# Where x^T comes from: transposes on TensorE, or VectorE's block transposes and a scratch in device memory

**Trace summary.** The page is one execution under the profiler, slowest core; times in us unless marked ns, Lnnn a source line. Parts: engine busy times, 40 slices in busy tenths (PEclk is TensorE's granted clock), DMA queues, the critical chain, the costliest instruction groups (busy, mean ns, idle before and its releaser), DMA issues.

```text
span 1267.0 us, 32607 instructions
## 1 busy us (share of the span) xinstructions
PE 1251.3 (99%) x13467; PEld 1104.9 (87%) x13467; DVE 978.8 (77%) x1410; ACT 655.8 (52%) x1133; POOL 6.6 (1%) x14
## 2 busy tenths in 40 slices
PE   6999999999999999999999999999999999999998
PEld 4888888888888888888888888888888888888887
DVE  8998878778877778777788777887778877777743
ACT  6554565545655446555465554555555555544553
POOL 0000000000000000000000000000000000100000
PEclk9999999999999999999999999999999999999999
DMA  9111100111011111001110111100111101110000
GB/s 307 47 45 45 37 22 33 45 45 46 14 41 37 45 46 34 24 33 45 45 45 14 38 40 45 45 25 33 33 45 45 45 14 38 39 45 14 14 14 14
DMA packets 13953, 53.31 MB, mean 42 GB/s; under 512 B 1392, under 2 KB 5232, under 8 KB 13680
## 3 DMA queue, kind: packets, MB, share of 16 engines
q1 hardware_dynamic: 13808, 51.25, 11.8%
HBM read 38.66 MB, written 12.58 MB: 40 GB/s over the span
## 4 chain that ended last, share of the span: by engine, by line
PE 98%; DVE 2%; DMA 0%; ACT 0%; issue 0%; DVEq 0%; ACTq 0%
PE ps L476 61%; PE ps L530 35%; PE ps L477 1%; PE ps L447 1%; DVE prod L769 0%; DVE attn L774 0%; DMA probs<-in_weight_gen 0%; PE ps L585 0%; DVE up_lo L847 0%; DVE probs L903 0%; DVE stat L901 0%; DVE attn L769 0%; DVE attn_main L780 0%; DVE hid_lo L805 0%; DVE out_sb L820 0%
## 5 line engine op out<-in xcount | busy, mean ns | idle before, releaser
L690 ACT ACTIVATE silu<-ps 128x512 f32<-128x512 f32 x384 | 230.1, 599 | 462.9 <-PE ps L476 461.3
L530 PE MATMUL ps<-down_w,hid_hi 64*128 64x384 f32 x3072 | 458.3, 356 | 0.0
L863 DVE TENSOR_TENSOR hid<-ps,silu 128x512 f32<-128x512 f32 x384 | 264.2, 688 | 198.9 <-PE ps L477 98.1
L530 PE MATMUL ps<-down_w,hid_lo 64*128 64x192 f32 x3072 | 389.9, 250 | 0.0
L530 PEld LDWEIGHTS ps<-down_w,hid_lo 64*128 64x128 f32 x3072 | 293.1, 187 | 10.7
L530 PEld LDWEIGHTS ps<-down_w,hid_hi 64*128 64x128 f32 x3072 | 288.4, 184 | 8.8
L805 DVE TENSOR_TENSOR hid_lo<-hid,hid_hi 128x512 fp32r<-128x512 f32 x384 | 262.3, 683 | 9.9 <-ACT hid_hi L665 9.9
L665 ACT CAST hid_hi<-hid 128x512 fp32r<-128x512 f32 x384 | 235.9, 614 | 28.1 <-PE ps L530 28.0
L769 DVE TENSOR_TENSOR prod<-slab,probs 128x768 f32<-128x768 f32 x192 | 182.8, 953 | 3.7
L774 DVE TENSOR_TENSOR attn<-attn,prod 128x768 f32<-128x768 f32 x160 | 152.3, 952 | 0.0
L476 PE MATMUL ps<-xt_hi,up_hi 64*128 64x512 f32 x384 | 150.5, 392 | 0.7 <-DVE up_lo L847 0.7
(11 more groups left out here) (92 smaller groups left out, 2654.9 us busy)
## 6 DMA issues: line engine op xcount, KB each, us to landing
slab<-in_x SPq DMA_DIRECT2D x29, 960.0 KB
out<-out_sb SPq DMA_DIRECT2D x31, 384.0 KB, 2.3
probs<-in_weight_gen SPq DMA_DIRECT2D x1, 2912.0 KB, 16.9
slab<-in_x SPq DMA_DIRECT2D x2, 840.0 KB
up_raw<-in_moe_w_gate SPq DMA_DIRECT2D x4, 288.0 KB, 9.7
down_raw<-in_moe_w_out SPq DMA_DIRECT2D x2, 576.0 KB, 7.1
up_raw<-in_moe_w_val SPq DMA_DIRECT2D x4, 192.0 KB, 10.3
slab<-in_x SPq DMA_DIRECT2D x2, 288.0 KB, 4.3
```

The costliest lines, as they stand in the source:

```text
L530: last = nc.tensor.matmul(down_ps[:, place(t), 0:width], part[rows, t * P:(t + 1) * P], down_w[rows, j, 0:width], start=enters and (j, hal ...
L690: nc.scalar.activation(silu[j % 2][:], gate_ps[bank(n, par, j, final)], ACT.Silu).then_inc(silu_done, 1)
L863: nc.vector.tensor_tensor(hid[j % RING][:], value_ps[bank(n, par, j, final)], silu[j % 2][:], ALU.mult).then_inc(hid_done, 1)
```

**Starting point.**

| what | value |
|---|---|
| median of 3 runs | 1268.7 us (1268.66 to 1270.01) |
| profiled execution, its time | 1268.78 us |
| its span | 1267.0 us |
| TensorE (PE) busy | 1251.3 us, 99% of the span |
| VectorE (DVE) busy | 978.8 us, 77% |
| ScalarE (ACT) busy | 655.8 us, 52% |
| chain that ended last | PE 98%, DVE 2% |
| granted clock of TensorE | 9 tenths or more in every slice |
| DMA | 53.31 MB, mean 42 GB/s, 13953 packets |

**Task.**

```python
w = softmax(weight_gen, axis=-1)                      # [4, 4096, 8, 7]
x_unf = windows of 7 rows of x, zero-padded in front  # x: [4, 4096, 192]
attn = einsum('bshk,bskhg->bshg', w, x_unf)           # [4, 4096, 192]
x = attn.reshape(16384, 192)
g, val = x @ w_gate, x @ w_val                        # d_ff = 1536
out = (silu(g) * val) @ w_out                         # [16384, 192], fp32
```

**Modification.** Groups 0 and 1 get x^T as before. From group 2 on, VectorE transposes the convolved group in blocks of 32 x 32 (slot 6), ScalarE rounds the high part of the result (slot 7), VectorE subtracts it (slot 7), and SyncE writes both parts into a scratch in device memory, four transfers for each part, and reads each back with five: the main channels, the two swapped halves, and the tail twice. TensorE waits for the high part's five at its first pass of slot 0 and for the low part's at the seventh pair of passes. The order of tokens in a group's columns is another, so each group's store is four transfers of 32 partitions, in pieces of 768 bytes, where it was one. The last step of the convolution becomes one instruction that writes in the order of the blocks. The last run of the group before moves from slot 1 into slot 2's up-projection, behind its first pair of passes, and the run (5, 1) of slot 8 joins (6, 0) in slot 9.

```diff
 RUNS_IN_SLOT = [
     (),
-    (((-4, 1), (-3, 0)), ((-3, 1), (-2, 0)), ((-2, 1), (-1, 0)), ((-1, 1),)),
-    (),
+    (((-4, 1), (-3, 0)), ((-3, 1), (-2, 0)), ((-2, 1), (-1, 0))),
+    (((-1, 1),),),
...
-    (((3, 1), (4, 0)), ((4, 1), (5, 0)), ((5, 1),)),
-    (((6, 0),),),
+    (((3, 1), (4, 0)), ((4, 1), (5, 0))),
+    (((5, 1), (6, 0)),),
...
             def store(g, par, shift=FIRST_GROUP):
+
                 sp.wait_ge(out_copied, g + 1)
-                sp.dma_start(out_own[:, bass.ds((g + shift) * GX, GX)], out_sb[par][:]).then_inc(out_free[par], 16)
+                for t in range(GT):
+                    rows = slice(t * BLOCK, (t + 1) * BLOCK)
+                    sp.dma_start(out_quarters[:, :, bass.ds((g + shift) * GX + t * D, D)],
+                                 out_sb[par][rows, :].rearrange("p (r d) -> p r d", d=D)).then_inc(
+                        out_free[par], 16)
+
+            def flip(g, par, turn):
...
+                for h, (ready, src) in enumerate(((turned_high, turned_hi), (turned_low, turned))):
+                    sp.wait_ge(ready, g - PE_GROUPS + 1)
+                    dst = flipped[par][h][:, :].rearrange("(b i) (r e) -> r i b e", i=BLOCK, r=QUARTERS)
+                    for r in range(QUARTERS):
+                        rows = slice(r * BLOCK, (r + 1) * BLOCK)
+                        sp.dma_start(dst[r], src[rows, :].bitcast(F32).rearrange(
+                            "p (b e) -> p b e", b=CBLOCKS)).then_inc(put[par][h], 16)
+                for h, (x_t, swap, tail) in enumerate(((xt_hi, swap_hi, tail_hi), (xt_lo, swap_lo, tail_lo))):
+                    sp.wait_ge(put[par][h], 16 * PUTS * (turn + 1))
+                    src = flipped[par][h]
+                    for dst, rows in ((x_t[par][:], slice(0, P)), (swap[par][LOWER, :], UPPER),
+                                      (swap[par][UPPER, :], LOWER), (tail[par][LOWER, :], slice(P, D)),
+                                      (tail[par][UPPER, :], slice(P, D))):
+                        sp.dma_start(dst.bitcast(F32), src[rows, :]).then_inc(got[par][h], 16)
...
+            with sp.Fori(0, (NG - 6) // 2) as it:
+                store(2 * it, 0)
+                flip(2 * it + 2, 0, it)
+                load_slab(2 * it + 4, 0)
+                store(2 * it + 1, 1)
+                flip(2 * it + 3, 1, it)
+                load_slab(2 * it + 5, 1)
...
+                elif j == 0 and n < PE_GROUPS:
+                    pe.wait_ge(x_twin, 4 * n + 2)
                 elif j == 0:
-
-                    pe.wait_ge(x_twin, 4 * n + 2)
+                    pe.wait_ge(got[par][0], 16 * GETS * (n // 2))
...
                 both(up_hi[:, 0, :], xt_hi[par], start=True)
+                for run in behind_first_pass:
+                    down(run)
                 both(up_lo[:, 0, :], xt_hi[par])
...
+                elif j == 0 and n >= PE_GROUPS:
+                    pe.wait_ge(got[par][1], 16 * GETS * (n // 2))
                 both(up_hi[:, 0, :], xt_lo[par])
...
                     for at, run in enumerate(runs):
-                        if (j, at) == (xt_slot(n), len(runs) - 1) and not final:
-
-                            pe.wait_ge(conv_steps, (n + 2) * NC)
+                        if first and (j, at) == (PE_XT_SLOT, len(runs) - 1):
+
+                            pe.wait_ge(conv_steps, 2 * NC)
                             pe.wait_ge(hid_done, slot(n, j))
-                            transposes(n + 1, 1 - par)
...
+                            transposes(1)
+                        down(run)
...
-                    if j == xt_slot(n) and not final:
-                        split_xt_hi(act, n + 1, 1 - par)
-                    if j == twin_slot(n) and not final:
-                        twin_hi(act, n + 1, 1 - par)
-                    if j == twin_slot(n) + 1 and not final:
-                        twin_lo(act, n + 1, 1 - par)
...
+                    if j == SPLIT_SLOT and not first and not final:
+
+                        act.wait_ge(x_turned, n + 2 - PE_GROUPS)
+                        nc.scalar.copy(turned_hi[:], turned[:].bitcast(F32)).then_inc(turned_high, 1)
...
+                elif not (isinstance(g, int) and g < PE_GROUPS):
...
+                    ins = nc.vector.tensor_tensor(
+                        attn_blocks, attn[:].rearrange("p (t b c) -> p t b c", t=GT, c=BLOCK),
+                        prod[k % 2][:].rearrange("p (t b c) -> p t b c", t=GT, c=BLOCK), ALU.add)
...
-                    if j == xt_slot(n) and not final:
-                        split_xt(n + 1, 1 - par)
+                    if first and j == PE_XT_SLOT:
+                        split_xt(1, 1)
+                    if j == TURN_SLOT and not first and not final:
+
+                        dve.wait_ge(conv_steps, (n + 2) * NC)
+                        nc.vector.transpose(turned[:].bitcast(F32), attn_parts[:]).then_inc(x_turned, 1)
+                    if j == SPLIT_SLOT and not first and not final:
+                        dve.wait_ge(turned_high, n + 2 - PE_GROUPS)
+                        nc.vector.tensor_tensor(turned[:], turned[:].bitcast(F32), turned_hi[:],
+                                                ALU.subtract).then_inc(turned_low, 1)
```

More of the change, by code:

```diff
@@ L67 @@
 AHEAD_SLOT = 9
-XT_SLOT = 8
-FIRST_XT_SLOT = 9
+PE_GROUPS = 2
+PE_XT_SLOT = 9
+TURN_SLOT, SPLIT_SLOT = 6, 7
 RUNS_IN_SLOT = [
     (),
-    (((-4, 1), (-3, 0)), ((-3, 1), (-2, 0)), ((-2, 1), (-1, 0)), ((-1, 1),)),
-    (),
+    (((-4, 1), (-3, 0)), ((-3, 1), (-2, 0)), ((-2, 1), (-1, 0))),
+    (((-1, 1),),),
     (((0, 0),),),
@@ L103 @@
 OUT_SLOT = 1
+LATE_RUN_SLOT = 2
 RING = 4
@@ L138 @@
 HALF = P // 2
+BLOCK = 32
+QUARTERS = P // BLOCK
+CBLOCKS = D // BLOCK
+PUTS = QUARTERS
+GETS = 5
 LAST_LOADS = 3
@@ L149, in build @@
     out_own = out.rearrange("b s d -> (b s) d") if len(out.shape) == 3 else out
-    out_own = out_own.rearrange("(p t) d -> p (t d)", t=TPP)
+    out_quarters = out_own.rearrange("(r i t) d -> i r (t d)", r=QUARTERS, t=TPP)
     ctx = ExitStack()
@@ L175, in build @@
         attn = sb("attn", [P, GX])
-        attn_main = sb("attn_main", [P, GT, P])
-        attn_tail = sb("attn_tail", [P, GT * TAIL])
+        attn_parts = sb("attn_parts", [P, GX])
+        attn_main = attn_parts[:, 0:GT * P].rearrange("p (t c) -> p t c", t=GT)
+        attn_tail = attn_parts[:, GT * P:GX]
+        attn_blocks = attn_parts[:].rearrange("p (b t c) -> p t b c", b=CBLOCKS, t=GT)
         xt_hi = [sb(f"xt_hi{i}", [P, GCOLS], F32R) for i in range(2)]
@@ L193, in build @@
         out_sb = [sb(f"out_sb{i}", [P, GX]) for i in range(2)]
+        turned = sb("turned", [P, GX], F32R)
+        turned_hi = sb("turned_hi", [P, GX], F32R)
+        flipped = [[nc.dram_tensor(f"flipped_{part}{i}", (D, GCOLS), F32) for part in ("hi", "lo")]
+                   for i in range(2)]
         ps = ctx.enter_context(nc.psum_tensor("ps", [P, 8 * 512], F32))
@@ L224, in build @@
         x_twin = sem("x_twin")
+        x_turned = sem("x_turned")
+        turned_high = sem("turned_high")
+        turned_low = sem("turned_low")
+        put = [[sem(f"put_{part}{i}") for part in ("hi", "lo")] for i in range(2)]
+        got = [[sem(f"got_{part}{i}") for part in ("hi", "lo")] for i in range(2)]
         first_swap = sem("first_swap")
@@ L263, in split_xt_hi @@
         def split_xt_hi(act, g, par):
-            main, tails = xt_tiles(g, par)
+            main, tails = xt_tiles(g)
             act.wait_ge(xt_ready, g + 1)
@@ L287, in main_columns @@
         def main_columns(tile):
-            return tile[:].rearrange("p (t v c) -> p v t c", v=2, c=HALF)
+            return tile[:].rearrange("p (v c) -> p v c", v=2)
         def tail_columns(tile, h):
-            return tile[LOWER, :].rearrange("p (u h v c) -> p v u h c", h=2, v=2, c=HALF)[:, :, :, h, :]
+            return tile[LOWER, :].rearrange("p (v w h c) -> p v w h c", v=2, h=2, c=BLOCK)[:, :, :, h, :]
         def softmax_tiles(g, count):
@@ L302, in is_first, with bank @@
             return isinstance(n, int) and n == 0
[L304 to L313, removed]
+        def bank(n, j):
+            return (j + (not is_first(n) or j > PE_XT_SLOT)) % 2
         def place(t):
@@ L320, in tiles_at, with xt_tiles @@
             return tile[:].rearrange("p (l h d) -> p h l d", l=2, h=2)
[L322 to L330, removed]
+        def xt_tiles(g):
+            pair = ps[:, 0:4 * 512].rearrange("p (b v c) -> p b v c", v=2, b=2)[:, 1 - g]
+            main = pair[:, :, 0:GT * HALF]
+            tail = pair[:, :, GT * HALF:(GT + GT // 2) * HALF].rearrange("p v (w c) -> p v w c", c=BLOCK)
             return main, (tail[LOWER], tail[UPPER])
@@ L394, in store @@
                 sp.wait_ge(out_copied, g + 1)
-                sp.dma_start(out_own[:, bass.ds((g + shift) * GX, GX)], out_sb[par][:]).then_inc(out_free[par], 16)
-            load_slab(2, 0)
[L398 to L405, removed]
@@ L406, in _ @@
-            store(NG - 5, 1)
-            load_last(NG - 1, 1)
```

(109 more changed lines are left out.)

**Outcome.** The kernel now needs 1.1% more time.

The changed kernel took 1282.2 us, median of 4 runs (1279.07 to 1286.63), against 1268.72 us (1268.66 to 1270.01): a ratio of 1.0108, with a 95% interval of 1.0096 to 1.012. It is slower by 13.5 us. Its runs lie 7.6 us apart where those of before lie 1.4 us apart.

What follows compares the result with a forecast made beforehand. TensorE, busy for 99% of the span, was taken to bound the kernel. From 1268.7 us, 12.6 off for transposes, 0 to 2 off for the moved run and 1 added for stores gave 1256.5 us, range 1252 to 1266.

Steps and rivals of the forecast that it cites:

- TensorE is the bound, and twelve transposes cost 0.42 us a group, 12.6 us in all: TensorE's stream, groups 2 to 31: without its twelve transposes each group saves 0.42 us, 30 groups 12.6 us.
- The moved run gives 0 to 2 us: Last run, moved behind slot 2's first pass: may win back a small gap of TensorE's, 0 to 2 us in all.
- The stores at the end cost 1 us: Kernel's end: four stores per half in place of one, about three more issues of 0.35 us, +1 us.
- VectorE and ScalarE do not bound: VectorE's work about even, ScalarE loses six copies and gains one; neither bounds the kernel.
- The read-back fits, narrowly: Chain through device memory at a group's start: low parts land at 637 to 640.3 us, wanted at 640.8.
- The prediction's rival: Group heads: gets land 2 us later, TensorE waits about 1.5 us in 30 groups, about 1300 us; slower: chance 0.13.

**Why the prediction was wrong.**

The prediction was 1256.5 us (1252 to 1266), faster with a chance of 0.84. Measured were 1282.2 us.

**The main cause.** The change takes what it was forecast to take off TensorE, and adds two costs that are larger: TensorE waits at the groups' starts until the low parts of x^T have come back through device memory, and ScalarE stands for 3.5 to 4.4 us behind each of the five branches back of its loop, which holds TensorE up or makes that wait longer. With TensorE's wait put off to slot 6 (its passes before that taking weights in place of x^T) and the loops of ScalarE and VectorE written out, all transfers kept, the kernel took 1256.7 us; with the wait put off alone 1269.3 us; with the loops written out alone 1275.3 us; with neither 1282.2 us. In the changed kernel's own trace nearly all of the loss shows as the wait for the low parts: the first pass on them comes 18.1 us late in sum over 30 groups, 8.6 us of it in the five groups behind the branches, where writing out the loops left 3.8 us. The two costs make up 25.5 us, and the gain is 12.1 us: 1268.8 - 12.1 + 25.5 = 1282.2.

**TensorE is the bound, and twelve transposes cost 0.42 us a group, 12.6 us in all: right.** The period of a group that waits for nothing fell from 38.73 to 38.24 us, and 0.06 us of that is the moved run's.

**The moved run gives 0 to 2 us: right.** Alone it gave 1.8 us (1267.0 us), 0.06 us a group.

**The stores at the end cost 1 us: mis-sized.** From the last group's first copy of the down banks to the end of the span lie 4.2 us in the kernel before and 6.8 us in the one with late wait and written-out loops, 2.6 us more. Eight issues in a row took 3.9 us there, not 0.35 us each. 30 x 0.49 - 2.6 is the 12.1 us of gain.

**VectorE and ScalarE do not bound: right on their work, wrong on their instructions.** VectorE's block transpose took 0.98 us and ScalarE's wide copy 0.84 us. But ScalarE's instructions were late, which the prediction put at nothing without a reason. In the kernel before, ScalarE went on 0.22 us after a branch back, and VectorE stood for 2.7 to 3.0 us after its own, which cost nothing, as TensorE was not held. In the changed kernel VectorE goes on after 0.25 us and ScalarE after 3.5 to 4.4 us. With TensorE's wait put off, such stops of 3.4 to 5.5 us, amid transfers of up to 302 GB/s, made five periods 1.3 to 3.5 us longer. With half the bytes in each get they were 3.1 to 3.6 us, and the five periods exceeded 38.24 us by only 0.7 to 1.1 us. So more bytes go with a longer stop, but most of it does not look like theirs: VectorE's 2.7 to 3.0 us fell with 8 GB/s or less on the queues. No run has the changed loops without the new transfers. Why ScalarE's loop stops and VectorE's no longer does stays open.

**The read-back fits, narrowly: the step that failed.** The prediction put the last landing at 637 to 640.3 us against a need at 640.8, and took the fit of one typical group for that of all thirty. (By its own terms the early end was 627.2 + 18 x 0.35 + 2.3 = 635.8 us, not 637.) The margin was about 0.7 us: in a group of the trace after, the first put goes out at 593.02 and the low parts are wanted at 606.2, 13.2 us later, 0.4 us sooner than the prediction's 13.6, as the transposes between the two are gone; 18 issues, begun over some 9.2 us, and a median landing of 3.3 us (the prediction had 2.3) make 12.5 us. What used the margin up: a landing of the tail's low part spreads from 2.7 to 5.2 us, and in 24 of 30 groups one issue takes 0.5 to 1.6 us longer than usual, each time while a 16 KB packet of instructions is fetched. In 20 groups the low parts came too late, in 6 of them by more than 1 us. This line shows the landing that ended the longest period, in the trace's chain (start, us, what):

```profile
289.42 5.03 DMA tail_lo<-flipped_lo
```

That group's first put went out at 278.86, so the landing came 15.6 us after it, 2.4 us too late. The prediction's rival, that the gets land 2 us later and TensorE waits at each group's head, had the mechanism right and its size too large: it allowed 1.5 us in each group, 45 us in all; the wait costs 12.9 us beside the looped engines and 18.6 us with the loops written out, as most groups wait for less than 1 us or not at all.

**What the chain is made of.** Both parts count. With every get cut to half its bytes (the other half of the columns kept old values) and all issues kept, the landing fell from 3.3 to 2.2 us, TensorE's idle time for it from 15.5 us to 1.3 us, and the kernel took 1264.7 us. How much fewer issues at the same bytes would bring stays open: the one kernel that tried it changed how the transfer is spread.

**The clock.** In the longest period of the changed kernel, 42.4 us, TensorE's first low pass came at 294.50 in place of 292.06, 2.4 us late, after 2.28 us of idle time. The period is 4.2 us too long: the other 1.7 us went in the stretch behind it, which ran at a granted clock of 0.50, 1.2 GHz. It is the only such stretch of that trace between 16 us and 1274 us; a wait of 2.58 us at 452.66 us was followed by none. With the wait put off there were two, each of 3.4 us, behind idle times of 1.68 and 1.81 us at two of the loops' ends, so the clock is part of what those ends cost.

**What to carry to other kernels.**

A chain of transfers between two uses of a buffer has to fit in its worst group, not in its median one: add up its issues at the back-to-back price (0.45 to 0.6 us here), its landings at their longest (5.2 us here), and compare with the slack of the shortened period, since what makes the bound engine faster also brings the deadline nearer. Count in, too, that one issue of a long chain may be held up (by 0.5 to 1.6 us here, in 24 of 30 groups). When the streams of looped engines change, look at each engine's first instruction behind its branch back: a stop of some 3 us that cost nothing on one engine may turn up on another that has less room. Writing the loops out removed it here; whether other traffic alone would do was not tried. Taking the wait away without taking the work away, with other data in the passes, separates the two in one run.

**What the runs showed of the hardware that was not expected.**

- Behind a branch back one of the looped engines stood still: VectorE for 2.7 to 3.0 us in the kernel before (ScalarE 0.22 us), ScalarE for 3.5 to 4.4 us in the changed one (VectorE 0.25 us), for 3.1 to 3.6 us with half the bytes in the gets, and for up to 5.5 us with the wait put off. Writing the loops out took the five affected periods from 39.6 to 41.7 us to 38.24.
- All 27 issues of over 0.9 us in the changed kernel, from group 2 on, overlapped a 16 KB packet of instructions and ended 0.22 to 0.39 us after it. That the issue waits for the fetch is argued from this; no run separates the two.
- A get whose source repeats 64 rows twice ran on two of 16 DMA engines, at about 50 GB/s, and made the kernel 1.25 times as long as the one before.
- Issues of transfers took 0.35 us alone and 0.45 to 0.6 us back to back, with single ones up to 2.08 us.
- The spread of run times grew with the waits for transfers: 7.6 us in the changed kernel, 0.3 us with late wait and written-out loops.
